# First layer of a fused attention and two-layer kernel: elementwise work on 768 columns an instruction, products in pairs

## What was changed

In layer 1 two tiles make a pair j (J1 = 8 a chunk). Each elementwise instruction takes both tiles of a pair, 768 columns, and the semaphores between ScalarE and VectorE count pairs. The buffers `eb`, `ab` and `gHL` are twofold and twice as wide. VectorE's program now takes numerator of pair j, low part of pair j - 1, then the extra work of the round, then mish of the same pair j; ScalarE's takes exp of j, high part of j - 1, inverse of j, then extra work. TensorE makes two up-products, then the two down-products of pair j - 2. Seven units of layer 2 are split in the last chunk (pairs 2 to 7: one, one, one, one, two, one), always between the inverse and mish, and the others three a round from unit 7 on. The root is sharpened in pair 3 and the input scaled in pairs 4 and 5. One unit's slot is dropped and one more is held in `late`.

```diff
@@ tables
-LAG = 4
+J1 = F1 // 2
-    if u == 0:
-        return 2 * F1
-    return F1 + (u - 1) // 2 if u % 2 else (u - 2) // 2
+    return F1 + u // 2 if u % 2 == 0 else u // 2
-        UNITS2_AT = [[f - 5] if 5 <= f < F1 - 2 else
-                     [u for u in range(9 + 3 * (f - F1), 12 + 3 * (f - F1)) if u < UNITS2] if f >= F1 else []
-                     for f in range(F1 + F2)]
+        UNITS2_AT = ([], [], [0], [1], [2], [3], [4, 5], [6])
+        UNITS2_THEN = [[u for u in range(7 + 3 * f, 10 + 3 * f) if u < UNITS2] for f in range(F2)]
@@ ScalarE
-                act.activation(eb[f % 4][:], ps[:, f % 4, 0:N], ACT.Exp).then_inc(e_done, 1)
+                act.activation(eb[j % 2][:].rearrange("p (f n) -> p f n", f=2), ps[:, 2 * (j % 2):2 * (j % 2) + 2, 0:N],
+                               ACT.Exp).then_inc(e_done, 1)
@@ ScalarE, chunk1
-                    if f >= 3 or not first:
-                        g_high(s - 3, f - 3)
-                    if f == LAG and not first:
+                    if j == 2 and not first:
                         evacuate_x2(c - 1)
-                    exp_h(s, f)
-                    if f >= 1 or not first:
-                        inverse(s - 1, f - 1)
-                    if f == 6 and not last:
+                    exp_h(s, j)
+                    if j >= 1 or not first:
+                        g_high(s - 1, j - 1)
+                    if j == 3 and not last:
                         x_high(c + 1, 1 - par)
+                    inverse(s, j)
                     if last:
-                        if f == 7:
+                        if j == 2:
                             guess_rms(0)
-                        if f == 13:
+                        if j == 6:
                             xn_high(0, 0)
-                        for u in UNITS2_AT[f]:
+                        for u in UNITS2_AT[j]:
                             unit2_high(u)
@@ VectorE, chunk1
-                    if f == 6 and last:
-                        mean_square(0, 3)
-                    if f == 7 and not last:
+                    mish_numerator(s, j)
+                    if j >= 1 or not first:
+                        g_low(s - 1, j - 1)
+                    if j == 4 and not last:
                         x_low(c + 1, 1 - par)
-                    mish_numerator(s, f)
-                    if f >= 3 or not first:
-                        g_low(s - 3, f - 3)
-                    if f >= 1 or not first:
-                        mish(s - 1, f - 1)
                     if last:
-                        for u in UNITS2_AT[f]:
+                        if j == 2:
+                            mean_square(0, 3)
+                        if j == 3:
+                            sharpen_rms(0)
+                        if j in (4, 5):
+                            scale_x2(range(2 * j - 8, 2 * j - 6))
+                        for u in UNITS2_AT[j]:
                             unit2_low(u)
+                    mish(s, j)
@@ TensorE
-                need(pe, g_done, s - 3)
+                if f % 2 == 0:
+                    need(pe, g_done, s // 2 - 1 if isinstance(s, int) else J1 * c + f // 2 - 1)
+            def down_pair(s, c, j, weights):
+                for f in (2 * j, 2 * j + 1):
+                    down(s, c, f, weights)
+                for j in range(J1):
+                    s = J1 * c + j
+                    for f in (2 * j, 2 * j + 1):
+                        if not first or f >= 2:
+                            up(F1 * c + f, c, f, par, first, last)
+                    if j >= 2:
+                        down_pair(s - 2, c, j - 2, first)
+                    elif not first:
+                        down_pair(s - 2, c - 1, J1 + j - 2, False)
@@ TensorE, end of layer 1
-            down(CHUNKS * F1 - 4, CHUNKS - 1, F1 - 4, False)
-            down(CHUNKS * F1 - 3, CHUNKS - 1, F1 - 3, False)
+            down_pair(CHUNKS * J1 - 2, CHUNKS - 1, J1 - 2, False)
             gate_val(0, 0, 0, 0, True)
-            down(CHUNKS * F1 - 2, CHUNKS - 1, F1 - 2, False)
+            down_pair(CHUNKS * J1 - 1, CHUNKS - 1, J1 - 1, False)
             gate_val(1, 0, 1, 0, True)
-            down(CHUNKS * F1 - 1, CHUNKS - 1, F1 - 1, False)
```

More of the change, by code:

```diff
@@ L166, in w2 @@
         def w2(u):
-            return late[u - 33] if u >= 33 else slot_of(w2_slot(u))
+            return late[u - 32] if u >= 32 else slot_of(w2_slot(u))
         ps = ctx.enter_context(nc.psum_tensor("ps", [P, 8, 512], F32))
@@ L985, in up, with down @@
                 mm.then_inc(up_done, 1)
-            def down(s, c, f, weights):
+            def down(j, c, f, weights):
                 if weights:
```

113 lines of the change are left out of this document (51 added, 62 removed).

## The program it belongs to

```python
x = attention(q, k, v)                    # (2304, 512)
h = x @ w_in                              # (2304, 2048)
g = h * np.tanh(softplus(h))              # "mish"
x = g @ w_out                             # (2304, 512)
rms = np.sqrt(np.mean(x * x, axis=-1, keepdims=True) + 1e-06)
xn = x / rms * rms_g
gate = xn @ w_gate                        # (2304, 1536)
val = xn @ w_val
out = (silu(gate) * val) @ w_out2
```

## The kernel as it stood

| | |
|---|---|
| median of 3 executions | 1040.47 us (1039.99 to 1040.73) |
| the profiled execution | 1039.37 us, span of its instructions 1037.5 us |
| TensorE busy | 1000.6 us (96%), mean granted clock 0.996 |
| VectorE busy | 662.6 us (64%) |
| ScalarE busy | 438.4 us (42%) |
| GpSimd busy | 175.1 us (17%) |

### Profiler output for the unedited kernel

One profiled execution on the slowest core, in us unless ns is written; L12 is line 12 of the kernel. 1 busy time (PEld: TensorE's weight loads), 2 busy tenths in 40 slices (PEclk: granted clock), 3 DMA queues, 4 the chain that ended last, 5 costly groups with the idle time before them and its releaser, 6 DMA issues.

```text
span 1037.5 us, 17920 instructions
## 1 busy us (share of the span) xinstructions
PE 1000.6 (96%) x6724; PEld 918.3 (89%) x6724; DVE 662.6 (64%) x1275; ACT 438.4 (42%) x948; POOL 175.1 (17%) x149
## 2 busy tenths in 40 slices
PE   6999999989999999999998899999999999999997
PEld 4776666789999999999998799999999899999996
DVE  5888788889999998999999965522323224124111
ACT  3555454444454555545455544523224224214212
POOL 3455456300000000000300130111130031031000
PEclk9999999999999999999999999999999999999999
DMA  7556765211010000101011225120020020200101
GB/s 172 156 156 164 186 170 149 86 53 31 2 62 1 33 30 31 31 0 61 0 52 54 79 61 175 41 61 1 1 61 1 3 61 1 61 1 1 31 1 31
DMA packets 105279, 60.91 MB, mean 59 GB/s; under 512 B 60784, under 2 KB 95728, under 8 KB 105200
## 3 DMA queue, kind: packets, MB, share of 16 engines
q1 hardware_dynamic: 105200, 59.86, 20.4%
HBM read 45.62 MB, written 14.22 MB: 58 GB/s over the span
## 4 chain that ended last, share of the span: by engine, by line
PE 84%; DVE 8%; issue 3%; SPq 3%; DMA 1%; ACT 1%; ACTq 0%; DVEq 0%
PE ps L1041 26%; PE ps L1001 15%; PE ps L983 15%; PE ps L1059 13%; PE ps L954 3%; PE ps L941 3%; PE ps L947 3%; PE ps L929 1%; SPq L276 1%; DVE elementwise L785 1%; DVE elementwise L788 1%; DMA x_scratch<-xT 1%; DVE gHL L795 1%; PE ps L961 1%; DVE elementwise L782 1%
## 5 line engine op out<-in xcount | busy, mean ns | idle before, releaser
L983 PE MATMUL ps<-xHL,w_in_slots 128*128 128x384 f32 x1152 | 204.2, 327 | 2.3 <-DVE elementwise L791 1.6
L1001 PE MATMUL ps<-gHL,w_early 128*128 128x384 f32 x1008 | 180.9, 330 | 13.9 <-DVE gHL L795 13.8
L983 PEld LDWEIGHTS ps<-xHL,w_in_slots 128*128 128x128 f32 x1152 | 190.6, 190 | 3.0 <-issue 2.9
L1001 PEld LDWEIGHTS ps<-gHL,w_early 128*128 128x128 f32 x1008 | 167.5, 191 | 17.2 <-DVE gHL L795 13.2
L1041 PE MATMUL ps<-xHL,w_in_slots 128*128 128x384 f32 x864 | 151.5, 326 | 1.1 <-issue 1.1
L1041 PEld LDWEIGHTS ps<-xHL,w_in_slots 128*128 128x128 f32 x864 | 142.9, 189 | 3.3 <-issue 1.8
L876 DVE TENSOR_TENSOR ub<-ps,silu 128x384 f32<-128x384 f32 x72 | 40.1, 557 | 147.7 <-PE ps L1041 128.9
L626 ACT ACTIVATE uHL<-ub 128x384 fp32r<-128x384 f32 x72 | 37.7, 523 | 217.3 <-PE ps L1059 196.6
L879 DVE TENSOR_TENSOR uHL<-ub,uHL 128x384 fp32r<-128x384 f32 x72 | 51.2, 711 | 121.4 <-ACT uHL L626 121.4
L545 ACT ACTIVATE elementwise<-ps 128x384 f32<-128x384 f32 x96 | 47.1, 491 | 162.5 <-PE ps L983 146.7
L1041 PE MATMUL ps<-xHL,w_early 128*128 128x384 f32 x648 | 114.1, 326 | 0.0
(11 more groups left out here) (116 smaller groups left out, 1472.2 us busy)
## 6 DMA issues: line engine op xcount, KB each, us to landing
stage<-in_moe_w_out SPq DMA_DIRECT2D x28, 256.0 KB, 3.3
x_scratch<-xT SPq DMA_DIRECT2D x16, 288.0 KB, 3.4
xraw<-x_scratch SPq DMA_DIRECT2D x12, 384.0 KB, 4.1
x_scratch<-x2sb SPq DMA_DIRECT2D x6, 768.0 KB, 3.4
xraw<-x_scratch SPq DMA_DIRECT2D x6, 768.0 KB, 5.6
...
```

The source lines that it names most:

```text
L983: mm = pe.matmul(ps[:, f % 4, 0:N], w[:, b, t], alternate(xHL[par][:, a, t]), start=n == 0, stop=n == 11, skip_group_check=True)
L1001: mm = pe.matmul(ps[:, 4 + t, 0:N], slot_of(f)[:, b, t * P:(t + 1) * P], alternate(gHL[f % 4][:, a]), start=f == 0 and n == 0, stop=f == F ...
```

## A guess before measuring

TensorE was taken to bound the kernel, VectorE a near second. Terms 0 + 1.5 - 0.8 - 3.8 - 1.7 + 2.2 = -2.6 us took the profiled 1039.4 to 1036.8; with 1.1 for the median, 1037.9, range 1033 to 1043.5.

## On the chip

Run time went down by 0.53%.

| | before | after |
|---|---|---|
| median | 1040.47 us (1039.99 to 1042.6, 5 executions) | 1035.56 us (5 executions: 1034.77 to 1035.66, and one disturbed one of 1477.53, which is left out of the ratio) |
| ratio | | 0.9947 [0.9932, 0.9963] |
| profiled execution | 1039.37 us, span 1037.5 | 1035.66 us, span 1033.9 |
| TensorE busy, granted clock | 1000.6 us, 0.996 | 998.9 us, 0.992 |
| VectorE, ScalarE busy | 662.6, 438.4 us | 625.0, 415.6 us |

A forecast was written before the change was run, and what follows sets the result against it.

The forecast's parts named there:

- The round of a pair: Layer 1: VectorE's round for two tiles takes 7.17 us, below TensorE's 7.81, so TensorE still sets the pace.
- rival of too long a round: Layer 1: waiting for log and exp pushes VectorE's round past 7.81 us; 1054 us at 8.2; chance 0.12.
- Term 1, the start: Start of layer 1: one 4.1 us TensorE stop replaces two, stops even, slow clock adds 1.5 us, bounds 0 and 2.3.
- Term 2: Stop of TensorE at 398.9: VectorE's hole at the loop's return fits inside the room; -0.8 us.
- Term 3, the squares: Chunk 4, squares on GpSimd: 3.4 us lost, just the room; a 0.3 stop for 4.1; -3.8 us.
- a lock: Rival, chunk 4: blocked instructions lose up to 1.1 us each, the stop stays; 3.8 more, 1041.7 us; chance 0.12.
- Term 4, the last chunk: Last chunk: a 7.8 us stop before pair 6's down-products, 1.6 of slow clock, end at 89.8 against 91.5; -1.7 us.
- VectorE comes in some 1.5 late: Last chunk: VectorE enters about 1.5 us late; pair 2's mish starts at 27.65 us from the first up-product.
- Term 5, layer 2: Chunk 0 of layer 2: late units stop TensorE 1.3 and 1.8 us, an earlier stop goes; +2.2 us, bounds 0 and 3.2.

The follow-up runs named there:

- e12: The changed kernel's order of pairs, with every layer 1 elementwise instruction on VectorE and ScalarE as two of 384 columns; 1034.31 us, ratio 0.993.
- e0: The changed kernel run once more, unchanged; 1035.47 us, ratio 0.9935 to the kernel before.
- e1: The changed kernel with the units of rounds 7 to 9 of layer 2's chunk 0 taken ahead of root, scalings and x_high; 1032.72 us, ratio 0.9909.
- e5: The changed kernel with nine units in the last chunk and three a round from unit 9 on, as before the change; 1035.38 us, ratio 0.9928.
- e2: The changed kernel with the low part of layer 2's first input taken by VectorE in pair 7 instead of GpSimd; 1033.32 us, ratio 0.991.
- e9: The changed kernel with ten further squares on GpSimd ahead of its own nine instructions of chunk 4; 1038.75 us, ratio 0.9977.
- e7: The changed kernel with idle matmuls on TensorE before tile 4 of chunk 0 and before the last chunk's pair 6 down-products; 1033.38 us, ratio 0.9918.
- e4: The kernel before with only the unit table changed: seven units in the last chunk, three a round from unit 7 on; 1041.3 us, ratio 0.9995.
- e6: The changed kernel with mish's four wide instructions made eight of 384 columns, both halves in turn; 1036.53 us, ratio 0.9947.

## Afterwards

### Why the prediction was right, and where a size was off

- *The round of a pair* (7.17 against 7.81): right, 7.27. The rival of too long a round didn't happen, in e12 neither.
- *Term 1, the start* (+1.5): the stop was forecast at 4.1 and measured at 4.10; the mechanism was right and the clock's share too small. 24 products took 6.5 us (220.87 to 227.39), 2.6 more than 3.9, so that chunk 0 is 2.2 longer. Between kernels that don't differ there chunk 0 varies: 57.7, 57.8 and 57.8 in after, e0 and e1, 58.3 in e5, but 56.8 and 56.9 in e2 and e9. So the term is good to about 1 us, and the nearness of 1.5 to 2.2 owes something to luck. e7 shows that it is the clock: with it kept up, chunk 0 is 0.3 shorter than before.
- *Term 2* (-0.8): right, -1.0 over chunks 1 to 3.
- *Term 3, the squares* (-3.8): right, -4.1, the upper end of the gain; no stop in place of 0.3. A blocked instruction lost 0.6 to 0.7, as the row of before said, and not the up to 1.1 that the prediction priced a lock at. That does not refute a lock. GpSimd's sum takes 1.00 us with VectorE idle, so the 1.19 from which the 1.1 was taken already held a wait; beside wide instructions it is 1.60. GpSimd thus loses 0.2 us beside a narrow instruction and 0.6 beside a wide one. The difference of 0.4 is that between the two instructions of VectorE (0.55 and 0.96), while VectorE loses 0.6 to 0.7 beside either. It looks as if the two took turns, with GpSimd holding VectorE for some 0.6 of its 1.00 us; that is an estimate from these durations, and sharing at a lower rate is not ruled out. The Trainium skill, "SBUF — State Buffer", "Who interferes with whom", calls the shared port pair an exclusive lock, and says that a VectorE instruction with two SBUF inputs contends with a GpSimd one that reads SBUF. This trace agrees on which ones are held: L790, with one input in PSUM, and L768, with a single input, took their usual 0.96 and 0.55 us next to the squares (509.33 and 510.20). It agrees too with GpSimd's long subtraction, 3.55 us for 0.7 (and 2.9 off the stop in e2).
- *Term 4, the last chunk* (-1.7): the chain of steps was right, the size 1.1 too small: -2.8. The step that was mis-sized is "VectorE comes in some 1.5 late" and mish at 27.65. It was at 26.8, and every numerator behind it 0.8 to 0.9 earlier than forecast: 39.2, 47.5 and 55.8 against 40.05, 48.4 and 56.7; VectorE waits in pair 2 for the mean's chain anyway, which took in the lateness. The stop was 7.4 for 7.8, the clock 1.8 for 1.6, the end 88.8 for 89.8. By e4 and e5 this gain goes with the table of units rather than with the pairs.
- *Term 5, layer 2* (+2.2): right, +2.2, with stops of 1.17 and 1.57 for 1.3 and 1.8. e4 shows it without the pairs, e1 takes it away.
- *Not forecast*: 0.9 less in the rest of layer 2. The timeline of before has two idle times put down to issue, 0.43 and 0.66 us near 815 and 818, after has one of 0.45 near 812. No experiment was made on these. With attention's 0.8 they are of the size of what separates one execution from the next, and make the difference between the spans, 3.7, uncertain by about 1.
- *Work* taken off VectorE and ScalarE: forecast 46 and 35 us, measured 38 and 23. It counted for nothing, as said.
- *Noise*: the runs of the kernel before were taken to differ by under 0.1%. Its five executions differ by 0.25% (1039.99 to 1042.6), and the eleven beside e1 by 0.6%, so that "faster" at 0.2% was drawn too finely. "Faster" had a chance of 0.45 only, and the range held no change as well.

The terms came to -2.6 and the stretches to -3.7; the medians are 4.9 apart. The median of the three runs of before was taken as 1.1 above the profiled execution, while that of after is its profiled execution's, 1035.6 and 1035.7; the last 1.2 us are that, which is chance.

Why the change brings so little for 61 us less work: e6 and e12 say that the width brings nothing by itself, e4 that the seven units bring nothing on balance. What brings the time is the new order. The trace puts it down to the room between a pair's g and its bank's next user, which takes in the squares of chunk 4 and the return of the loop (5.1 us); e9 shows that what goes beyond the room is lost. The order also moved the input's low part (`x_low`) behind the numerator of pair 4, and no run keeps that at its old place, so what the room alone brings is not shown apart. The last chunk's 2.8 us go with the table of units. Given back are 4.4 us: the slow clock behind a stop that the pairs made longer, and two units of that table that come late.
